# Output tokens of attention in tiles of 128, 128, 128, 128, 32 and 32, and a token MLP in tiles of 128

### What is the reference?

```python
def phi(x):                                   # 128 features and their negatives
    proj = x @ w_phi; proj = proj - max(abs(proj))
    return concat([exp(proj), exp(-proj)])
q_p, k_p = phi(q), phi(k)
kv = einsum('bhsf,bhsd->bhfd', k_p, v);  z = sum(k_p, axis=2)
x = (q_p @ kv) / (q_p @ z + 1e-6)             # to (B, S, D)
u = x + real(fft(fft(x, axis=1), axis=2))
u = u + relu(norm(u) @ w_ch1) @ w_ch2         # channel MLP 1, 2048 hidden
u = u + (relu(u.T @ w_tok1) @ w_tok2).T       # token MLP, 256 hidden
out = u + relu(u @ w_ch1') @ w_ch2'           # channel MLP 2, 1536 hidden
```

### What was edited?

Attention's output tokens go into four tiles of 128 and two of 32. The two tails of 32 share one matmul tile of 64 columns for each head, and both heads share one output group, so that `dve_norm` spreads them with four small products. The folds pair tile 0 with 5, 1 with 4 and 2 with 3; unused rows of tiles 0 and 5 are cleared by GpSimd at the start. The Fourier tables and the order of tokens follow. The token MLP takes four tiles of 128 and one of 64 instead of six of 96; its loads and stores are two transfers each. The counts of waits follow.

```diff
-FRONT = HALF // T
+FRONT = 3
+TILE_OF = (1, 2, 0)
+ROWS = (128, 128, HALF - 256)
...
+FULL, LEFT = S // 128, S % 128
+KT = FULL + 1
...
-    x_all = at("x_all", [T, SLOTS, NT, D], F32, 0)
+    x_all = at("x_all", [128, SLOTS, 2 * FRONT, D], F32, 0)
...
+        tokens = dram["u"][b].rearrange("t p d -> (t p) d")
+        full, rest = tokens[0:512].rearrange("(t p) d -> p t d", p=128), tokens[512:S].rearrange("(t p) d -> p t d", t=2)
+        sp.dma_start(full, x_of(b)[:, 1:5]).then_inc(u_stored[b], 16)
+        sp.dma_start(rest, x_of(b)[0:ROWS[2], 0:6:5]).then_inc(u_stored[b], 16)
...
-            for t in range(NT):
+            for t in range(4):
                 for sign in range(2):
                     for half in range(2):
-                        first = (2 * sign + h) * S + T * t + 64 * half
+                        first = (2 * sign + h) * S + 128 * t + 64 * half
                         col = 512 * h + V1 * t
-                        last = nc.tensor.matmul(num[64 * half:64 * half + 64, col:col + V1],
-                                                eq_flat[:, first:first + 64], kvs[:, h, V1 * sign:V1 * sign + V1],
-                                                start=(sign == 0), stop=(sign == 1))
+                        nc.tensor.matmul(num[64 * half:64 * half + 64, col:col + V1],
+                                         eq_flat[:, first:first + 64], kvs[:, h, V1 * sign:V1 * sign + V1],
+                                         start=(sign == 0), stop=(sign == 1))
+        for sign in range(2):
+            for h in range(2):
+                first = (2 * sign + h) * S + 512
+                last = nc.tensor.matmul(num[64 * h:64 * h + 64, 4 * V1:5 * V1], eq_flat[:, first:first + 64],
+                                        kvs[:, h, V1 * sign:V1 * sign + V1], start=(sign == 0), stop=(sign == 1))
         last.then_inc(num_done, 1)
...
-            deep = T + 1 if cosine and t == 0 else T
+            deep = 128 if t else ROWS[2] + (1 if cosine else 0)
...
-        rows = T + 1 if m == FRONT - 1 else T
-        cols = slice(T * m, T * m + rows)
+        rows = ROWS[m] + 1 if m == FRONT - 1 else ROWS[m]
+        cols = slice(128 * m, 128 * m + rows)
...
-            nc.scalar.copy(even[:, q % 2, :], four_bank(b, i)[0:T, 0:FREQ]).then_inc(even_copied, 1)
+            rows = slice(0, ROWS[at_])
+            nc.scalar.copy(even[rows, q % 2, :], four_bank(b, i)[rows, 0:FREQ]).then_inc(even_copied, 1)
...
-        src = num[0:T, :].rearrange("p (h c) -> p h c", h=2)[:, :, 0:NT * V1].rearrange("p h (t c) -> p h t c", c=V1)
+        src = num[:, :].rearrange("p (h c) -> p h c", h=2)[:, :, 0:5 * V1].rearrange("p h (t c) -> p h t c", c=V1)
         nc.vector.tensor_scalar(den[:, :, :], src[:, :, :, DH], 1e-6, None, ALU.add).then_inc(den_done, 1)
         dve.wait_ge(den_done, p.n + 1)
         nc.vector.reciprocal(rden[:, :, :], den[:, :, :]).then_inc(rden_done, 1)
         dve.wait_ge(rden_done, p.n + 1)
         b, column = p.n // 4, (p.n % 4) * (2 * DH)
+        if p.n == 0:
+            dve.wait_ge(x_cleared, 2)
         if b >= SLOTS and p.n % 4 == 0:
-            dve.wait_ge(u_stored[b - SLOTS], 16)
-        out = x_of(b)[:, :, column:column + 2 * DH].rearrange("p t (h d) -> p h t d", h=2)
-        by = rden[:, :, :].rearrange("p h (t o) -> p h t o", o=1).broadcast_to([T, 2, NT, DH])
-        nc.vector.tensor_tensor(out, src[:, :, :, 0:DH], by, ALU.mult).then_inc(x_done, 1)
+            dve.wait_ge(u_stored[b - SLOTS], 32)
+        out = x_of(b)[:, 1:5, column:column + 2 * DH].rearrange("p t (h d) -> p h t d", h=2)
+        by = rden[:, :, 0:4].rearrange("p h (t o) -> p h t o", o=1).broadcast_to([128, 2, 4, DH])
+        nc.vector.tensor_tensor(out, src[:, :, 0:4, 0:DH], by, ALU.mult)
+        for h in range(2):
+            for side in range(2):
+                rows = slice(64 * h + ROWS[2] * side, 64 * h + ROWS[2] * side + ROWS[2])
+                out = x_of(b)[0:ROWS[2], 5 * side, column + DH * h:column + DH * h + DH]
+                last = nc.vector.tensor_scalar(out, src[rows, 0, 4, 0:DH], rden[rows, 0, 4:5], None, ALU.mult)
+        last.then_inc(x_done, 1)
...
-        nc.vector.tensor_tensor(fold_s[:, :, cols], x[:, 0:FRONT, cols], x[:, FRONT:NT, cols],
+        nc.vector.tensor_tensor(fold_s[:, :, cols], x[:, 0:FRONT, cols], x[:, 5:2:-1, cols],
...
     def gpsimd(pool):
+        for tile in (0, 5):
+            nc.gpsimd.memset(x_all[:, :, tile, :], 0.0).then_inc(x_cleared, 1)
...
+        tokens = src[b].rearrange("t p d -> (t p) d")
+        sp.dma_start(x[b][:, 0:FULL, :], in_tiles(tokens)).then_inc(x_loaded[b], 16)
+        sp.dma_start(x[b][0:LEFT, FULL, :], tokens[128 * FULL:S]).then_inc(x_loaded[b], 16)
 
     def sp_store(sp, b):
-        sp.wait_ge(tile_done, NT * b + NT)
-        sp.dma_start(dst[b].rearrange("t p d -> p t d"), x[b][:, :, :]).then_inc(stored[b], 16)
+        tokens = dst[b].rearrange("t p d -> (t p) d")
+        sp.wait_ge(tile_done, KT * b + FULL)
+        sp.dma_start(in_tiles(tokens), x[b][:, 0:FULL, :]).then_inc(stored[b], 16)
+        sp.wait_ge(tile_done, KT * b + KT)
+        sp.dma_start(tokens[128 * FULL:S], x[b][0:LEFT, FULL, :]).then_inc(stored[b], 16)
...
-    FIRST = [(t, j) for t in range(NT - 2) for j in range(MT)] + [(t, j) for j in range(MT) for t in (NT - 2, NT - 1)]
-
-    SECOND = [(t, j) for j in range(MT) for t in range(3)] + [(t, j) for t in range(3, NT) for j in range(MT)]
+    FIRST = [(t, j) for t in range(KT - 2) for j in range(MT)] + [(t, j) for j in range(MT) for t in (KT - 2, KT - 1)]
+
+    SECOND = [(t, j) for j in range(MT) for t in range(3)] + [(t, j) for t in range(3, KT) for j in range(MT)]
...
+            k = rows_of(t)
+            last = passes(hid[j][:, :], w1_hi[k, t, cols], w1_lo[k, t, cols], x_hi[k, t, :], x_lo[k, t, :],
+                          t == 0, t == KT - 1)
...
-            cols = slice(T * t, T * t + T)
-            last = passes(y[t % 3][0:T, :], w2_hi[:, j, cols], w2_lo[:, j, cols], h_hi[:, j, :], h_lo[:, j, :],
+                pe.wait_ge(tile_done, KT * b + t - 2)
+            cols = slice(128 * t, min(128 * t + 128, S))
+            last = passes(y[t % 3][rows_of(t), :], w2_hi[:, j, cols], w2_lo[:, j, cols], h_hi[:, j, :], h_lo[:, j, :],
...
-        TURN = NT - DC
+        TURN = KT - DC
...
-    return np.concatenate([np.arange(HALF), [HALF], np.arange(S - 1, HALF, -1)])
+    low = np.split(np.arange(HALF), [128, 256])
+    high = np.split(np.concatenate([[HALF], np.arange(S - 1, HALF, -1)]), [128, 256])
+    return np.concatenate([low[0], low[1], high[1], high[0], low[2], high[2]])
```

More of the change, by code:

```diff
@@ L423, in tensor @@
         pe.wait_ge(warm_set, 1)
-        for _ in range(WARM):
-            nc.tensor.matmul(num[:, 0:512], warm[:, 0:128], warm[:, :], start=True, stop=True)
+        for n in range(WARM):
+            nc.tensor.matmul(num[:, 512 * (n % 2):512 * (n % 2) + 512], warm[:, 0:128], warm[:, :], start=True, stop=True)
         pe.wait_ge(wphi_split, 1)
@@ L488, in act_fold @@
             act.wait_ge(odd_folded, 2 * b + 2)
-        rows = (T + 1, T)[k]
-        nc.scalar.copy(fold_hi[0:rows, k], folds[0:rows, k, :, 0:FREQ]).then_inc(fold_rounded, 1)
+        nc.scalar.copy(fold_hi[:, k], folds[:, k, :, 0:FREQ]).then_inc(fold_rounded, 1)
     def act_piece(act, b, i):
@@ L648, in dve_low @@
         dve.wait_ge(fold_rounded, 2 * b + k + 1)
[L649 to L651 removed]
+        nc.vector.tensor_tensor(fold_lo[:, k], folds[:, k, :, 0:FREQ], fold_hi[:, k], ALU.subtract).then_inc(fold_split, 1)
     def dve_piece(dve, b, i):
@@ L662, in dve_piece @@
             q = FRONT * b + at_
-            src = four_bank(b, i)[0:T, 0:FREQ]
+            rows = slice(0, ROWS[at_])
+            src = four_bank(b, i)[rows, 0:FREQ]
             dve.wait_ge(even_copied, q + 1)
@@ L666, in dve_piece @@
             wait_if(dve, added, q - 2)
-            nc.vector.tensor_tensor(less[:, q % 3, :], even[:, q % 2, :], src, ALU.subtract)
-            nc.vector.tensor_tensor(more[:, q % 3, :], even[:, q % 2, :], src, ALU.add).then_inc(parts_done, 1)
+            nc.vector.tensor_tensor(less[rows, q % 3, :], even[rows, q % 2, :], src, ALU.subtract)
+            nc.vector.tensor_tensor(more[rows, q % 3, :], even[rows, q % 2, :], src, ALU.add).then_inc(parts_done, 1)
     def dve_step(dve, k):
@@ L762, in pool_add @@
         pool.wait_ge(parts_done, q + 1)
[L763 to L768, removed]
+        rows = slice(0, ROWS[m])
+        a, z = less[rows, q % 3, :], more[rows, q % 3, :]
+        out = x_of(b)[rows, TILE_OF[m], :]
+        nc.gpsimd.tensor_tensor(out[:, 0:257], out[:, 0:257], a[:, 0:257], ALU.add)
+        nc.gpsimd.tensor_tensor(out[:, 257:D], out[:, 257:D], z[:, 255:0:-1], ALU.add)
+        out = x_of(b)[rows, 5 - TILE_OF[m], :]
+        nc.gpsimd.tensor_tensor(out[:, 0:257], out[:, 0:257], z[:, 0:257], ALU.add)
+        nc.gpsimd.tensor_tensor(out[:, 257:D], out[:, 257:D], a[:, 255:0:-1], ALU.add).then_inc(added, 1)
```

(54 more changed lines are left out.)

97 lines of the change are left out of this document (48 added, 49 removed).

### Where does the old version spend its time?

How to read it: one execution, slowest core, us unless ns; L and a number is a source line. 1 busy time by engine, 2 the same in 40 slices (tenths; PEclk the granted TensorE clock), 3 DMA queues, 4 the chain that set the end, 5 groups by cost and what they waited for, 6 DMA issues and landing times.

```text
span 1019.8 us, 18138 instructions
## 1 busy us (share of the span) xinstructions
PE 1007.2 (99%) x7731; PEld 901.7 (88%) x7731; DVE 373.0 (37%) x690; ACT 291.4 (29%) x580; POOL 184.1 (18%) x159
## 2 busy tenths in 40 slices
PE   7999999999999999999999999999999999999998
PEld 5989999989899999999999999777999999999997
DVE  5696777862331322222313213464121212121211
ACT  5765656654311111111111112362111111111110
POOL 3553546259800000000000000135000000000000
PEclk9999999999999999999999999999999999999999
DMA  6322241434410010010000300875000000101000
GB/s 199 99 75 75 75 121 51 134 115 150 150 38 25 1 62 1 1 62 0 32 30 0 101 1 1 236 258 196 1 31 31 31 32 25 37 17 45 11 22 31
DMA packets 47649, 66.34 MB, mean 65 GB/s; under 512 B 22432, under 2 KB 23392, under 8 KB 47456
## 3 DMA queue, kind: packets, MB, share of 16 engines
q1 hardware_dynamic: 45856, 59.10, 18.6%
q10 hardware_dynamic: 1728, 6.29, 1.8%
HBM read 46.51 MB, written 18.87 MB: 64 GB/s over the span
## 4 chain that ended last, share of the span: by engine, by line
PE 92%; POOL 4%; DVE 2%; ACT 1%; issue 1%; DMA 0%; SPq 0%; POOLq 0%; ACTq 0%; DVEq 0%
PE mlp_hid L1004 11%; PE mlp_hid L1006 11%; PE mlp_y L1019 11%; PE mlp_y L1020 11%; PE mlp_hid L1005 11%; PE mlp_y L1018 11%; PE num L323 4%; PE kv L309 4%; PE proj L280 2%; PE proj L282 2%; PE proj L281 2%; PE mlp_turn_in L989 1%; PE four L329 1%; PE pt L295 1%; POOL mlp_w_lo L966 1%; PE tok_y L1287 1%
## 5 line engine op out<-in xcount | busy, mean ns | idle before, releaser
L1122 DVE SCALAR_TENSOR_TENSOR mlp_h_lo<-mlp_hid,mlp_h_hi 128x384 fp32r<-128x384 f32 x168 | 93.7, 558 | 464.4 <-ACT mlp_h_hi L1054 464.4
L1004 PE MATMUL mlp_hid<-mlp_ut_hi,mlp_w_hi 128*128 128x384 f32 x672 | 229.3, 341 | 0.7 <-POOL mlp_w_lo L966 0.5
L1006 PE MATMUL mlp_hid<-mlp_ut_hi,mlp_w_lo 128*128 128x384 f32 x672 | 226.5, 337 | 0.0
L1054 ACT ACTIVATE mlp_h_hi<-mlp_hid 128x384 fp32r<-128x384 f32 x168 | 82.6, 492 | 500.7 <-PE mlp_hid L1006 500.7
L1005 PE MATMUL mlp_hid<-mlp_ut_lo,mlp_w_hi 128*128 128x384 f32 x672 | 225.5, 336 | 0.0
L1020 PE MATMUL mlp_y<-mlp_w_hi,mlp_h_lo 128*128 128x512 f32 x504 | 199.4, 396 | 0.0
L1019 PE MATMUL mlp_y<-mlp_w_lo,mlp_h_hi 128*128 128x512 f32 x504 | 198.9, 395 | 0.0
L1018 PE MATMUL mlp_y<-mlp_w_hi,mlp_h_hi 128*128 128x512 f32 x504 | 197.2, 391 | 0.3 <-DVE mlp_h_lo L1122 0.2
L966 POOL TENSOR_TENSOR mlp_w_lo<-mlp_w_raw,mlp_w_hi 128x1024 fp32r<-128x1024 f32 x26 | 61.8, 2394 | 411.5 <-DVE tok_x_lo L1342 396.5
L1004 PEld LDWEIGHTS mlp_hid<-mlp_ut_hi,mlp_w_hi 128*128 128x128 f32 x672 | 126.3, 188 | 6.8 <-issue 0.9
L1005 PEld LDWEIGHTS mlp_hid<-mlp_ut_lo,mlp_w_hi 128*128 128x128 f32 x672 | 126.3, 188 | 5.3
(11 more groups left out here) (123 smaller groups left out, 1135.2 us busy)
## 6 DMA issues: line engine op xcount, KB each, us to landing
mlp_u<-u_scratch SPq DMA_DIRECT2D x12, 768.0 KB, 4.5
mlp_w_raw<-in_w_mlp SPq DMA_DIRECT2D x14, 512.0 KB, 4.5
mlp_w_raw<-in_w_mlp ACTq DMA_DIRECT2D x12, 512.0 KB, 6.7
v<-in_v SPq DMA_DIRECT2D x16, 320.0 KB, 3.7
qk<-in_kT SPq DMA_DIRECT2D x16, 288.0 KB, 4.1
qk<-in_qT SPq DMA_DIRECT2D x16, 288.0 KB, 4.0
u_scratch<-x_all SPq DMA_DIRECT2D x4, 1152.0 KB, 6.4
x_scratch<-mlp_u SPq DMA_DIRECT2D x5, 768.0 KB, 3.5
```

Of the source, the lines that this page charges most:

```text
L1004: nc.tensor.matmul(out, w_hi[:, j, col], hi, start=(c == 0), stop=False)
L1006: last = nc.tensor.matmul(out, w_lo[:, nf - 1 - j, col], hi, start=False, stop=(c == DC - 1))
L1054: nc.scalar.activation(h_hi[:, j % 2, :], hid[j % 2][:, 0:BT], ACT.Relu).then_inc(h_rounded, 1)
L1122: nc.vector.scalar_tensor_tensor(out=h_lo[:, j % 2, :], in0=hid[j % 2][:, 0:BT], scalar=0.0, in1=h_hi[:, j % 2, :], op0=ALU.max, op1=ALU.s ...
```

### How long did it take before?

| | |
|---|---|
| median of 3 runs | 1022.28 us (1021.79 to 1023.0) |
| the profiled execution's own time | 1021.59 us |
| its span | 1019.8 us |
| mean granted TensorE clock | 0.998 |
| TensorE busy | 1007.2 us (99%), 7731 matmuls |
| VectorE busy | 373.0 us (37%) |
| ScalarE busy | 291.4 us (29%) |
| GpSimd busy | 184.1 us (18%) |
| attention and Fourier, beside them the first MLP's start | to about 217 us |
| token MLP | about 645 to 709 us |

### What was predicted before the run?

TensorE, at full clock with no idle time worth naming, was taken to bound the kernel. Attention 8.5 + token MLP 10.2 - block wait 1.4 - clearings 0.5 = 16.8 us faster, so 1005.5 us, range 1001.5 to 1010.

### Did it help?

Change in run time: -1.0%.

The kernel after took 1011.03 us (median of 4 runs, 1010.32 to 1012.7), the kernel before, with one run more than in the table ahead, 1022.03 us (4 runs). The ratio is 0.9896, with a 95% interval from 0.9878 to 0.9913: 11.0 us faster, where 16.8 us were forecast, and 1 us above the range.

The account below looks back on a forecast made before the run.

Parts of the forecast that it names:

- Fewer numerator matmuls: Attention: 96 numerator matmuls per pair become 72, 24 x 31 ns = 0.74 us per pair, 11.8 us over 16 pairs.
- The Fourier pieces keep their number of matmuls and their columns: no change: Fourier stage: with the number of matmuls and their columns kept, its time was to stay the same.
- VectorE gives part back: Attention: smaller VectorE products add roughly 0.6 us per pair, bringing pairs close to a VectorE bound; 8.5 us net remain.
- Token MLP: Token MLP: 36 + 36 matmuls per batch become 30 + 30 at 0.214 us each, saving 10.2 us in four batches.
- The wait for the second MLP's block: Start of the second channel MLP: TensorE arrives about 1.9 us sooner, its first block's load little sooner; about 1.4 us waiting.
- The clearing by GpSimd: Kernel start: GpSimd's two clearings of 128x1536 run before its first split, making it perhaps 0.5 us late.

### Why was the prediction wrong?

The forecast was 16.8 us faster; it came out 11.0. The direction and the share of each stage's fewer matmuls held. (A pair is a pair of heads; pairs are counted from 0, and the interval of a pair is that from the first keys-times-values, or kv, matmul of the pair before to its own.) The main cause of the miss is one term that was put at zero: changes of contraction depth, the number of rows that a matmul sums over, from one TensorE matmul to the next. They cost 5.75 us in the Fourier pieces. The attention part gained 2.0 us where 8.0 were forecast, the token MLP 8.3 where 8.8 were.

- **Fewer numerator matmuls (those of the attention output): right.** The forecast was 24 recorded matmuls of 31 ns, 0.74 us per pair. In pairs 1 to 3, where nothing else acts, the interval fell from 10.3 to 9.6 us: 0.71 us, 11.4 us over 16 pairs.
- **"The Fourier pieces keep their number of matmuls and their columns: no change": this step failed.** Number and columns did stay, but before, the three tiles that a piece sums over the sequence were 97 or 96, 96 and 96 rows deep; now one is 33 or 32 deep and two are 128, between neighbours of 128. Each change of depth delayed the next two matmuls by about 0.1 us each, 0.38 us per piece (about half of that in the piece with a single output row), with no wait in the trace. Making the short tile 128 deep (zeros added) took 4.5 us off the median and 5.75 us off the trace's stretch from the first kv to the token MLP. With 64-row tiles put into the kernel before, and no matmul more, it became 9.3 us slower. The kernel before already showed such delays, where it changed between 128 rows and one (0.20 us to the next start instead of 0.12). The Trainium skill says in "TensorEngine Tiling (Array Packing)", section Key Properties, that changing the tiling mode drains TensorE, and lists under Available Configurations modes of 128, 64 and 32 rows. The traces agree in this: about 0.19 us per change between 128 and 33 or 32 rows or between 96 or 128 and 64, none between 96, 97 and 128. That it is a drain, and that a matmul's depth alone picks the mode, no run here shows.
- **VectorE gives part back: right, and about the right size.** The forecast gave back 3.3 of the 11.8 us. The division of a pair's numerator by its denominator on VectorE now takes 0.69 + 4 x 0.276 us for its products instead of 0.95, so 0.84 us more (0.6 forecast). With three of the four small products left out, the stretch from the first kv to the token MLP was 3.6 us shorter; what is left of the attention's balance (11.4 less 5.75 less 1.95 gained) is 3.7 us. That the two numbers are so near is partly luck. Of the 3.7 us, 2.3 are missing in pairs 4, 5, 9 and 13 and 0.6 behind the last pair's kv, where leaving the products out won time. The other 0.8 are missing in the pairs with the Fourier pieces over the sequence (6, 7, 10, 11, 14 and 15), where leaving them out won nothing; their cause stays open. Where these pieces keep TensorE busy for 15 us, VectorE has room.
- **Token MLP: near in sum, wrong in its terms.** The forecast was 10.2 us less 1.4 us of waiting for the second MLP's block: 8.8. Measured: 8.3. The matmul's pace is 0.227 us (0.23 in the second product), not 0.214, since the wait for the rounded hidden values was overrated (1.5 us; it is about 0.3): 48 x 0.227 = 10.9 us. Against it stand 16 depth changes of 0.2 us, 3.2 us, of which nearly half hides that same wait (padding the 64-row tile to 128 won 0.43 of 0.8 us in the second batch), and 1.0 us in the third batch.
- **The wait for the second MLP's block, forecast at 1.4 us: did not come.** The store now goes in two parts, and the large one starts before the last tile is done. The loads were issued 4.3 us after the last batch's first matmul (685.73 against 681.46) instead of 6.6 (696.58 against 689.95), and the first transpose at 692.54 did not wait.
- **A wait that was not forecast took its place.** GpSimd splits the weights of the second MLP into high and low parts beside the token batches, and VectorE makes the low parts of the next batch's tokens (`x_lo`). In the kernel before, GpSimd's last split already reached into the first of two `x_lo` operations (2.63 us for both instead of 1.3), but TensorE did not wait. With batches of 14.5 us instead of 16.9 it reached in further: both took 3.4 us, the first alone 2.76, and TensorE waited 1.0 us. With one weight less in that chunk (and all depths full) the token stage was 1.4 us shorter; the kernel's median was 2.0 us lower.
- **The clearing by GpSimd, forecast at 0.5 us: nothing.** The clearings ran from 0.74 to 3.43 us, and GpSimd's first split started at 5.95 us, before at 5.93 us.

The fastest version, with the short tiles of the Fourier pieces and of the token MLP 128 deep and the weights in chunks of 2, 3, 4 and 3, took 1004.13 us against 1021.8, 17.7 us less. The pair that folds three pairs at once (pair 4, 12.4 us) also has a fold of VectorE that takes 1.37 us beside GpSimd's work instead of 0.54; the kernel before had it too.

### What carries over to other kernels?

When tiles are made larger with a small remainder, look at the contraction depth of each matmul and its neighbours, not only at the number and the columns: pad the remainder with zeros to the depth of its neighbours, if it is one among full ones (5.75 us here in the Fourier pieces, 1.1 us in the token MLP). A saving on the bounding engine counts only to the load of the next one in that step, so read the busy time of both in each kind of step; small leftover operations cost far more than their share of the elements (276 ns for 32x64, 691 ns for 128x512). When a period shrinks, look at what else was timed by it.

### What did the runs show of the hardware?

- A change of contraction depth between 128 (or 96) and 64, 33 or 32 rows cost TensorE about 0.19 us, spread over two starts (of 256 to 512 columns, fp32 in three passes, full granted clock); changes between 96, 97 and 128 rows cost nothing; at equal depth 64 and 96 rows ran at the same pace (0.13 us for 290 columns). A matmul of 33 rows was no faster than one of 128 (0.14 us).
- Small matmuls of 65 columns started 32 ns apart where their outputs, 64 rows high, alternate between the lower and upper 64 rows, and 64 ns apart where all, 32 rows high, go to rows 0 to 31. The Trainium skill has this in "TensorE: Matmul & The Clock Gate", section Why this matters for your kernels (small output tiles on distinct row slices run concurrently); these traces agree, but no run has outputs of the same height in both orders.
- A VectorE subtraction with both inputs in SBUF that started while GpSimd subtracted in SBUF ended only about 0.55 us after GpSimd's instruction, and the next one, with GpSimd through, took its usual 0.68 us. In the kernel after the first took 2.76 us, to 677.32, and GpSimd's ended at 676.77; in the kernel before it took 2.03 us, to 684.46 (GpSimd to 683.91), with chunks of 2, 3, 4 and 3 1.05 us, to 670.10 (GpSimd to 669.55). So it is a hold until GpSimd is through, not a slower pace. An operation just before, which reads one input from PSUM, kept its 0.69 us beside GpSimd. The timeline of the kernel after, where the 3.36 us are the two operations together:

```profile
672.00 4.76 POOL L990 TENSOR_TENSOR mlp_w_lo<-mlp_w_raw,mlp_w_hi 128x1024 fp32r<-128x1024 f32 x2
673.95 0.69 DVE L1386 SCALAR_TENSOR_TENSOR tok_h_lo<-tok_hid,tok_h_hi 128x512 fp32r<-128x512 f32 x1 [1.03 <-ACT tok_h_hi L1374]
674.56 3.36 DVE L1381 TENSOR_TENSOR tok_x_lo<-tok_x_zero,tok_x_hi 128x512 fp32r<-128x512 f32 x2
```
